# Decay masks of a fused attention and mixture-of-experts kernel, built by DMA from the powers of lambda: from a DRAM copy, or from one SBUF partition per head

### What does this kernel compute?

```python
def _attn_ref(q, k, v, lam):
    block = 64
    rel = pos[:, None] - pos[None, :]
    Dmask = np.where(rel >= 0, lam[:, None, None] ** rel[None, :, :], 0.0)
    lam_pow = lam[:, None, None] ** (pos[None, :, None] + 1)
    for b in range(nb):
        intra = np.einsum('bhic,bhjc->bhij', qb, kb) * Dmask[None]
        intra = np.einsum('bhij,bhjd->bhid', intra, vb)
        inter = np.einsum('bhid,bhde->bhie', qb * lam_pow[None], kv_state)
        out[:, :, sl] = intra + inter
        ...
# then _moe_ref (router, 512 -> 1024 -> 512, gate) and _moe2_ref (two experts a row)
```

### What does the change do?

`powz` is no longer stored to DRAM. Eight DMAs, one per head, read `powz` in SBUF: head h's line from partition h alone, with a step of minus one number for each of the 128 destination partitions and runs of 128 numbers (512 B). Even heads are issued by SyncE, odd heads by ScalarE, all once the powers are made. ScalarE issues its four ahead of its copies to `qpow`. The second `qkv` load, which stood ahead of the masks, is now behind SyncE's four mask DMAs.

```diff
-    SHIFTS = 4
-    COPIES = P // SHIFTS + SHIFTS - 1
...
-        pow_d = nc.dram_tensor("pow_d", (COPIES, H, ROW), F32, kind="Internal").ap()
...
-        def load_mask(eng, b):
-
-            eng.dma_start(mask[b::SHIFTS, :, :],
-                          bass.AP(tensor=pow_d.tensor, offset=b * (H * ROW - 1) + P,
-                                  ap=[[H * ROW - SHIFTS, P // SHIFTS], [ROW, H], [1, P]])).then_inc(mask_in, 16)
+        def load_mask(eng, h):
+
+            line = powz[h:h + 1, h, :]
+            eng.dma_start(mask[:, h, :], bass.AP(tensor=line.tensor, offset=line.offset + P,
+                                                 ap=[list(line.ap[0]), [-1, P], [1, P]])).then_inc(mask_in, 16)
...
             sp.wait_ge(pow_made, 1)
-            load_qkv(1, 1)
-            sp.wait_ge(pow_stored, 16)
-            for b in range(0, SHIFTS, 2):
-                load_mask(sp, b)
-            for j in range(2, 4):
+            for h in range(0, H, 2):
+                load_mask(sp, h)
+            for j in range(1, 4):
                 load_qkv(j, j)
...
             act.wait_ge(pow_made, 1)
-            act.dma_start(pow_d, powz[0:COPIES, :, :]).then_inc(pow_stored, 16)
+            for h in range(1, H, 2):
+                load_mask(act, h)
             for hh in range(2):
                 part = slice(hh * DH, (hh + 1) * DH)
                 nc.scalar.copy(qpow[part, :, :], powz[part, hh::2, P + 1:2 * P + 1]).then_inc(qpow_made, 1)
-            act.wait_ge(pow_stored, 16)
-            for b in range(1, SHIFTS, 2):
-                load_mask(act, b)
...
-            dve.wait_ge(mask_in, 16 * SHIFTS)
+            dve.wait_ge(mask_in, 16 * H)
```

More of the change, by code:

```diff
@@ L187, in moe_pipeline @@
         consts_made, zeros_made, zeroed, scans_made = sem("consts_made"), sem("zeros_made"), sem("zeroed"), sem("scans_made")
-        pow_made, pow_stored, mask_in, qpow_made = (sem(n) for n in ("pow_made", "pow_stored", "mask_in", "qpow_made"))
+        pow_made, mask_in, qpow_made = (sem(n) for n in ("pow_made", "mask_in", "qpow_made"))
         dve_step, pool_step = sem("dve_step"), sem("pool_step")
```

### What does the profiler show before the change?

The page is one execution under the profiler, slowest core; times in us unless marked ns, Lnnn a source line. Parts: engine busy times, 40 slices in busy tenths (PEclk is TensorE's granted clock), DMA queues, the critical chain, the costliest instruction groups (busy, mean ns, idle before and its releaser), DMA issues.

```text
span 719.0 us, 13666 instructions
## 1 busy us (share of the span) xinstructions
PE 650.1 (90%) x3733; PEld 532.0 (74%) x3734; DVE 351.0 (49%) x623; ACT 296.0 (41%) x443; POOL 197.2 (27%) x291
## 2 busy tenths in 40 slices
PE   2999379999999999872899999999999999999994
PEld 2888248888888888551588878888887887888883
DVE  3888675565566656118632626236244444522211
ACT  2345625464556456062522626235244444422220
POOL 2000021222122222100332434444443534433332
PEclk9999689999999999985999999999999999999998
DMA  6977768755675561452541545517236272211110
GB/s 189 377 268 244 263 203 341 260 171 203 214 240 183 189 232 46 157 184 79 175 165 59 182 153 176 185 59 245 93 96 231 91 250 75 67 62 59 44 58 19
DMA packets 40003, 118.44 MB, mean 165 GB/s; under 512 B 9533, under 2 KB 10557, under 8 KB 38413
## 3 DMA queue, kind: packets, MB, share of 16 engines
q1 hardware_dynamic: 27222, 89.51, 36.5%
q0 software_dynamic: 10608, 28.08, 11.5%
q10 hardware_dynamic: 2154, 0.60, 0.4%
HBM read 103.40 MB, written 18.43 MB: 169 GB/s over the span
## 4 chain that ended last, share of the span: by engine, by line
PE 74%; DMA 11%; DVE 5%; issue 5%; ACT 2%; POOL 2%; POOLq 0%; SPq 0%; DVEq 0%; ACTq 0%
PE bank L778 10%; PE bank L780 10%; PE bank L758 10%; PE bank L779 10%; PE bank L760 9%; PE bank L759 9%; DMA acc<-out_dram,picked_target 6%; PE bank L767 4%; PE bank L749 3%; DMA out_dram<-yrow,picked_target 2%; PE bank L652 2%; PE bank L645 2%; PE bank L632 2%; PE bank L846 1%; DVE yrow L1087 1%
## 5 line engine op out<-in xcount | busy, mean ns | idle before, releaser
L758 PE MATMUL bank<-W,xTh 128*128 (+1 forms) x360 | 148.9, 414 | 5.1 <-DVE xTl L1071 2.8
L778 PE MATMUL bank<-W,hTh 128*128 x360 | 141.0, 392 | 3.1 <-DVE yrow L1087 2.2
L760 PE MATMUL bank<-W,xTl 128*128 (+1 forms) x360 | 141.0, 392 | 0.0
L759 PE MATMUL bank<-W,xTh 128*128 (+1 forms) x360 | 140.5, 390 | 0.0
L780 PE MATMUL bank<-W,hTl 128*128 x360 | 140.4, 390 | 0.0
L779 PE MATMUL bank<-W,hTh 128*128 x360 | 140.1, 389 | 0.0
L528 ACT ACTIVATE hrow<-bank 128x512 f32<-128x512 f32 x90 | 53.7, 597 | 151.8 <-PE bank L760 151.8
L532 ACT CAST hTh<-bank 128x512 fp32r<-128x512 f32 x90 | 52.9, 587 | 147.2 <-PE bank L767 103.5
L1077 DVE TENSOR_TENSOR hTl<-bank,hTh 128x512 fp32r<-128x512 f32 x90 | 62.0, 689 | 91.7 <-ACT hTh L532 86.4
L1071 DVE TENSOR_TENSOR xTl<-bank,xTh 128x512 fp32r<-128x512 f32 x47 | 32.5, 692 | 122.6 <-ACT xTh L524 119.6
L778 PEld LDWEIGHTS bank<-W,hTh 128*128 128x128 f32 x360 | 67.6, 188 | 20.0 <-issue 6.2
(11 more groups left out here) (162 smaller groups left out, 642.7 us busy)
## 6 DMA issues: line engine op xcount, KB each, us to landing
raw<-moe_w_dram SPq DMA_DIRECT2D x64, 512.0 KB, 6.7
x_all<-moe_w_dram SPq DMA_DIRECT2D x64, 512.0 KB
qkv<-att_in_dram SPq DMA_DIRECT2D x12, 1024.0 KB, 7.7
x_d<-x_all SPq DMA_DIRECT2D x12, 256.0 KB, 8.1
out_dram<-zeros SPq DMA_DIRECT2D x1, 3072.0 KB, 13.5
x_all<-x_d SPq DMA_DIRECT2D x12, 256.0 KB, 5.4
xrow<-x_d,picked_ids POOLq DMA_INDIRECT x45, 3.6
gate_row<-gates_d,picked_gate POOLq DMA_INDIRECT x29
```

The source lines that it names most:

```text
L758: pe.matmul(h_ps[half][:, :], xTh[:, k, :], hi, start=(k == 0), stop=False)
L759: pe.matmul(h_ps[half][:, :], xTh[:, k, :], lo, start=False, stop=False)
L760: last = pe.matmul(h_ps[half][:, :], xTl[:, k, :], hi, start=False, stop=(k == KD - 1))
L778: pe.matmul(y_ps[:, :], hTh[:, k, :], hi, start=(k == 0), stop=False)
```

### How long did it take before?

| what | value |
|---|---|
| median of 3 runs | 721.25 us (718.61 to 724.28) |
| span of the profiled execution | 719.0 us |
| TensorE matmul busy | 650.1 us, 90% of the span |
| VectorE / ScalarE / GpSimd busy | 49% / 41% / 27% |
| TensorE share of the chain that ended last | 74% |
| DMA, ScalarE, issue share of that chain | 11% / 2% / 5% |
| TensorE busy in 0 to 8, 8 to 14, 14 to 18, 18 to 24 us | 1.50, 1.41, 1.24, 4.60 us |
| TensorE busy in 24 to 30, 30 to 40, 40 to 60 us | 6.00, 9.78, 19.56 us |

### Faster or slower?

Slower: a run takes 1.6% more time than it did.

The kernel takes 733.34 us (median of 4 runs, 732.92 to 733.89) where the kernel before takes 722.37 us beside it: a ratio of 1.0162, 95% interval 1.0123 to 1.0202, some 11 to 12 us slower. The span of the profiled execution went from 719.0 to 731.5 us. Ratios leave out runs over 1.5% above the fastest of the same kernel, here two of the kernel before (725.60 and 725.78 us) beside the last experiment.

What follows compares the result with a forecast made beforehand. The prediction took the first 19 us, where TensorE waits for masks, as the bound: masks near 28 us, 3 us of load, scores and mask product put tile 1's outputs 11 us later; 721 + 11 = 732 us, range 718 to 740.

Steps and rivals of the forecast that it cites:

- slow single-partition sources: Mask reads: each DMA takes 64 KB from one partition, so masks land near 28 us; slower by over 1%: chance 0.60.
- The removed round trip: Before the mask reads: the 5.13 us store and about 0.8 us to next issue go; reads start near 7.1, not 12.2.
- sources that cost nothing: Rival at the mask reads: round trip saved, 718.5 us; chance 0.37 together with a mild slowing under 1%.
- mask term: Mask reads from SBUF: 21 us in all, between 5 us if the source does not matter and 41 us.
- Neighbourhood: Mask sources: the estimate lies between the bounds, at 21 us, since eight neighbouring partitions serve sixteen engines.
- the rate of a port: Mask reads: two ports of about 27 GB/s each give 10 us side by side, 19 us one after the other.
- The load behind the masks: Second qkv load in SyncE's queue: up to 7.8 us by itself, of which 3 us remain behind the masks.
- what follows the load: Scores about 1 us and mask product 1.3 us, then outputs of tile 1 near 33 us instead of 22.22.
- all of the lateness to the end: From 24 us TensorE is busy nearly without a gap, so the 11 us at tile 1's outputs reach the end.

Runs made afterwards that it cites:

- the last experiment: Kernel before with only the order changed, second qkv load issued behind SyncE's two mask DMAs: 721.12 us against 718.14 for the kernel before, ratio 1.0037.

### Why was the prediction right, and which of its steps were off?

The prediction was 732 us, 11 us slower, from sources that cannot feed the DMA engines; the kernel took 733.34 us against 722.37, also 11 us slower, ratio 1.0162 (1.0123 to 1.0202). Direction and mechanism, slow single-partition sources, were right. That the size agrees so closely is luck: two misses of about 4 us cancelled, as told below.

**The main cause.** The change reads each head's mask from one partition of SBUF, head h from partition h, where before a DRAM copy was read. Meanwhile all DMA engines together move 25 GB/s, so 512 KB take 21 us and the masks land at 29.0 us instead of 18.0. It is the place of the source partitions that does it. With the odd heads read from partitions 33 to 39 instead of 1 to 7 the rate stayed at 25 GB/s and the time at 734.12 us. From partitions 65 to 71 the rate was 53 GB/s and the time 725.39 us. With every partition as a source eight DMAs of the same size landed in 2.0 us each. The Trainium skill, page "SBUF — State Buffer", section "Door 1: The DMA port swizzle", puts partitions 0 to 3 and 32 to 35 on one DMA port, 4 to 7 and 36 to 39 on a second, and those 64 higher on two others, about 27 GB/s each. The traces agree with that map in three rates: 25 GB/s where it puts both queues on one port, no change by 32, twice as much by 64. That partitions 4 to 7 are on a port apart from 0 to 3 rests here only on the 96 GB/s for 2 us with the sources 64 apart, and on the bump told below; no run changed only that.

**The removed round trip was right, and hidden.** The store and its wait are gone, and the reads start at 7.1 us. With every partition as a source the first outputs came at 17.7 us instead of 19.4, where the prediction had put "near 17" for sources that cost nothing. So the whole gain that fast sources brought in this order was 1.7 us of 720.

**The size of the mask term was near, by luck.** It had been set at 21 us between bounds of 5 and 41 us, because eight neighbouring partitions serve all engines; it was 22 us, from 7.1 to 29.0. Neighbourhood was the wrong reason: 32 partitions away is the same. Beside it the prediction had worked out 19 us from the rate of a port in that section of the Trainium skill, with two ports one after the other, and 10 us with both side by side. The first is the picture that fits. Each queue takes its reads in order, and both queues begin on partitions 0 to 3 and end on 4 to 7; the DMA rate shows one bump, of 70 GB/s from 18 to 19 us, where they would pass over. The bump is none of the second `qkv` load: all 154 packets of that microsecond are under 2 KB. Why it reaches 70, above the 53 GB/s of two sources 64 apart, stays open.

**The load behind the masks.** It was expected to need 3 us more than the masks; it came 3.6 us behind them (29.0 to 32.6). With the load put back ahead of the masks the kernel took 729.24 us and the first outputs came 4.3 us sooner. The order alone, in the kernel before, cost 2.3 us at the first outputs and a ratio of 1.0037 (1.0007 to 1.0067). So roughly a quarter of the 15.2 us by which the first outputs are late is the order, and the rest the slow sources.

**The step that failed: what follows the load.** The sum allowed 1 us for scores and 1.3 us for the mask product behind the load, and put the outputs of tile 1 at 33 us. They started at 37.3. Some 1.5 us of this had come about before: the load was there at 32.6, not 31. The rest is what follows it. The scores took 2.08 us, as they do in the kernel before at 13.16, also behind idle time; 1.09 us, on which an estimate of 1 us fits, is what they take from 25 us on. Why they take twice as long at first is not shown: the granted clock reads 1.00 in both stretches. And the outputs and the state update of tile 0 (1.97 and 0.88 us), which stand between in TensorE's order, had been left out. They hide tile 1's mask product. The lateness was 15 us there, not 11.

**A second miss, the other way.** The sum took all of the lateness to the end. The outputs are 15.2 us late, the first gather of the expert stage still 15 us (TensorE's first turn of rows at 110.3 instead of 95.1), but the end only 12.5 us in the two profiled executions, and 11 to 12 us in the timed ones. The two misses cancelled, and that is why the sum of 11 us came out. The total is off by 1.3 us, of which 1.1 us is the kernel before itself, 722.37 us beside the kernel after and not 721.25. From TensorE's first operation after the second router's choice to the end the traces have 389.9 us before and 388.2 after, with unchanged work. The kernel before spreads over 718.6 to 724.3 us by itself, so the profiles cannot say what took the 2.7 us back. But the three other runs with single-partition sources and whole masks also ended less late than their first outputs, by medians: 2.6 us less with the odd heads from partitions 33 to 39, 3.2 with 65 to 71 (6.3 us late at the first outputs, 3.1 at the end), 4.0 with the load ahead of the masks. The kernel before with only the order changed did not: 2.3 us late at the first outputs, a ratio worth 2.7 us at the end, within a wide interval. This stays open.

### What carries over to other kernels?

A DMA that fans one SBUF partition out to 128 costs by its source, not by its bytes. Eight such reads of 64 KB took 22 us here from the first issue to the last landing, where eight with all partitions as sources had moved by 11 us, 4 us after their first issue. So a trip through DRAM (11 us here, from the store's issue to the masks) can be the faster way. If the data exist in every partition, choose which partitions are read: with DMAs in flight at once 64 partitions apart, a loss of 1.6% became one of 0.3%. Spreading over other groups of four partitions was not run. And a slow DMA is paid again by what stands behind it in its queue, so put the loads that the next stage needs ahead of it.

### What was not expected of the hardware?

- The back pressure reaches the issuing engine: issues of the mask DMAs took up to 5.0 us on SyncE and 5.4 us on ScalarE, where the median is 0.6 us with all partitions as sources. ScalarE is held in its own program for 9.4 us, and its copies to `qpow` start at 17.8 instead of 9.0 us.
- The DMA share reads 0.66 while 25 GB/s move (9 to 17 us), and 1.01 at 391 GB/s (30 to 36 us). A busy share of two thirds can hide a rate sixteen times lower; the GB/s row shows it.
